# One DRAM row per partition for each expert's weights, and fewer, wider loads, in a one-core attention and mixture-of-experts kernel

## The diff under test

The host now writes each expert's weights as one array with one row for each of the 128 partitions: main, rest, and w2 behind each other. For the tile experts the 64 rest rows stand twice, for the two partition halves, so that rest is one transfer of 128 x 1024. For the slot experts the rest rows' first 512 columns belong to partitions 0 to 63 and the other 512 to partitions 64 to 127, so that rest takes 512 columns on 128 partitions instead of 1024 on 64. PE reads the third block of half g from partitions 64g to 64g+63, and DVE writes the third block of `s_T` to both partition halves (one more instruction). The slots' inputs come from bank 2 instead of bank 0.

Experts 0 to 3 come in one transfer each (128 x 5120), w1 of 4, 5 and 6 in one each (128 x 2560), every w2 of 4 to 7 in one, and w1 of 7 in two. The wait ahead of expert 3 is for `g_done` 4 instead of 5. w1 of 6 is issued behind expert 2 at `g_done` 6 instead of 7 behind the wait for the last tile, and w2 of 4 and 5 ahead of w1 of 7. PE waits for w1 of 4 to 7 as a whole ahead of `soft1(1)`, and for w2 of 4 to 7 as a whole ahead of `soft2(1)`.

```diff
         def weights_loaded(n):
-            return 16 + 64 * n
+            return 16 + 48 * n
...
+        V1N = 2 * F + F // 2
+        VN = V1N + W2N
...
+        def soft_w1(e, g, kk):
+            if kk == 2:
+                return soft_base(e)[64 * g:64 * (g + 1), 2 * F:V1N]
+            return soft_base(e)[:, g * F + kk * 512:g * F + (kk + 1) * 512]
...
-                if 0 in parts:
-                    sp.dma_start(W[:, ds(base, 2 * F)], expert(w1_main, "a p f -> (a p) f")).then_inc(weights_in, 16)
-                if 1 in parts:
-                    sp.dma_start(W[0:KD[2][1], ds(base + 2 * F, F)], expert(w1_rest, "a p f -> (a p) f")).then_inc(weights_in, 16)
-                    sp.dma_start(W[KD[2][1]:P, ds(base + 2 * F, F)], expert(w1_rest, "a p f -> (a p) f")).then_inc(weights_in, 16)
-                if 2 in parts:
-                    sp.dma_start(W[:, ds(base + W1N, W2N)], expert(w2, "a p d -> (a p) d")).then_inc(weights_in, 16)
+                rows = expert(w_rows, "a p f -> (a p) f")
+                for part_, (a, z) in enumerate(((0, 2 * F), (2 * F, W1N), (W1N, WN))):
+                    if part_ in parts:
+                        sp.dma_start(W[:, ds(base + a, z - a)], rows[:, a:z]).then_inc(weights_in, 16)
...
             def load_soft(e):
-                load_soft_w1(e)
-                load_soft_w2(e)
+                sp.dma_start(soft_base(e)[:, 0:VN], v_rows[e]).then_inc(first_soft_in, 16)
+
+            def load_soft_w1(e, a=0, z=V1N):
+                sp.dma_start(soft_base(e)[:, a:z], v_rows[e][:, a:z]).then_inc(soft_w1_in, 16)
+
+            def load_soft_w2(e):
+                sp.dma_start(soft_w2(e, 0, W2N), v_rows[e][:, V1N:VN]).then_inc(soft_w2_in, 16)
...
                     load_soft(0)
-                    sp.wait_ge(g_done, (WN + GRP * DM - 1) // (GRP * DM))
+                    sp.wait_ge(g_done, (VN + GRP * DM - 1) // (GRP * DM))
                     load_soft(3)
                 elif n == E + 1:
                     load_soft(1)
                     load_soft(2)
+                    sp.wait_ge(g_done, (VN + V1N + GRP * DM - 1) // (GRP * DM))
+                    load_soft_w1(6)
                 else:
                     load_soft_w1(4)
                     load_soft_w1(5)
-            sp.wait_ge(g_done, GROUPS - 1)
-            load_soft_w1(6)
-
-            for x in range(2):
-                sp.wait_ge(soft_h, x + 1)
-                load_soft_w1(7, (x,))
-            for x in range(2):
-                for e in range(GRP, E):
-                    load_soft_w2(e, (x,))
+            load_soft_w2(4)
+            load_soft_w2(5)
+
+            sp.wait_ge(soft_h, 1)
+            load_soft_w1(7, 0, F)
+            sp.wait_ge(soft_h, 2)
+            load_soft_w1(7, F, V1N)
+            load_soft_w2(6)
+            load_soft_w2(7)
...
             v_.tensor_tensor(s_T[0:r, 2, :], sT[0:r, 2, :], slot_inv[0:r, :], ALU.mult).then_inc(sin_ready, 1)
+            v_.tensor_tensor(s_T[r:P, 2, :], sT[0:r, 2, :], slot_inv[0:r, :], ALU.mult).then_inc(sin_ready, 1)
...
                 for g in range(2):
-                    pe.wait_ge(soft_w1_in[q][q * g], GRP * 64 // (q + 1))
+                    if q == 0:
+                        pe.wait_ge(sin_ready, g + 1)
+                        pe.wait_ge(first_soft_in, 16 * GRP)
+                    else:
+                        pe.wait_ge(soft_w1_in, 16 * (GRP + 1))
...
                 for kk in range(NF):
-                    if kk % (NF // 2) == 0:
-                        pe.wait_ge(soft_w2_in[q][q * kk // (NF // 2)], GRP * 32 // (q + 1))
+                    if q == 1 and kk == 0:
+                        pe.wait_ge(soft_w2_in, 16 * GRP)
...
+def _slot_expert_rows(w1, w2):
+    E, DM, F = w1.shape
+    main = w1[:, :2 * P].reshape(E, 2, P, 2, F // 2).transpose(0, 2, 3, 1, 4).reshape(E, P, 2 * F)
+    rest = w1[:, 2 * P:].reshape(E, DM - 2 * P, 2, F // 2).transpose(0, 2, 1, 3).reshape(E, P, F // 2)
+    return np.ascontiguousarray(np.concatenate([main, rest, _partition_rows(w2)], axis=2))
```

More of the change, by code:

```diff
@@ L44, in step, with build @@
         self.eng.wait_ge(self.sem, self.base + self.n)
-def build(nc, i_gate, f_gate, qk_rows, kvo_rows, w_gate, phi, w1_main, w1_rest, w2, v1_main, v1_rest, v2, out):
+def build(nc, i_gate, f_gate, qk_rows, kvo_rows, w_gate, phi, w_rows, v_rows, out):
     B, H, S = i_gate.shape
@@ L50, in build @@
     D = DM // H
-    F = w1_rest.shape[2]
+    F = w_rows.shape[2] * P // (3 * P + DM)
     SLOTS = phi.shape[1]
@@ L265, in weights_loaded @@
         def weights_loaded(n):
-            return 16 + 64 * n
-        W1_OF_6 = WN
+            return 16 + 48 * n
+        V1N = 2 * F + F // 2
+        VN = V1N + W2N
         def soft_base(e):
-            return {0: W[:, 2 * WN:3 * WN], 1: W[:, 0:WN], 2: arena[0][:, :], 3: ys[:, 0:WN], 4: arena[1][:, :], 5: W[:, WN:2 * WN]}[e]
-        def soft_w1(e, a, z):
-            return ys[:, W1_OF_6 + a:W1_OF_6 + z] if e == 6 else soft_base(1 if e == 7 else e)[:, a:z]
+            return {0: W[:, 2 * WN:3 * WN], 1: W[:, 0:WN], 2: arena[0][:, :], 3: ys[:, 0:VN], 4: arena[1][:, :], 5: W[:, WN:2 * WN],
+                    6: ys[:, VN:VN + V1N], 7: W[:, 0:WN]}[e]
+        def soft_w1(e, g, kk):
+            if kk == 2:
+                return soft_base(e)[64 * g:64 * (g + 1), 2 * F:V1N]
+            return soft_base(e)[:, g * F + kk * 512:g * F + (kk + 1) * 512]
         def soft_w2(e, a, z):
             if e < 6:
[L282 to L285, removed]
+                return soft_base(e)[:, V1N + a:V1N + z]
+            return soft_base(0 if e == 6 else 2)[:, a:z]
         PARTS = ((0, W1N), (W1N, WN))
@@ L301, in build @@
         weights_in = sem("weights_in")
-        soft_w1_in = [[sem("soft_w1_in_first")], [sem(f"soft_w1_in_second{x}") for x in range(2)]]
-        soft_w2_in = [[sem("soft_w2_in_first")], [sem(f"soft_w2_in_second{x}") for x in range(2)]]
+        first_soft_in, soft_w1_in, soft_w2_in = sem("first_soft_in"), sem("soft_w1_in"), sem("soft_w2_in")
         dve_chain = sem("dve_chain")
@@ L1552, in _ @@
                 o, n = KD[kk]
-                last = mm(bank[0][0:n, P + kk * SLOTS:P + (kk + 1) * SLOTS], acc[:, o:o + n], fold_w[:, :], start=True, stop=True)
+                last = mm(bank[2][0:n, P + kk * SLOTS:P + (kk + 1) * SLOTS], acc[:, o:o + n], fold_w[:, :], start=True, stop=True)
             last.then_inc(sin_tr, 1)
-            pe.wait_ge(sin_ready, 1)
+            ALL_ROWS = slice(0, P)
             def soft1(q):
                 for g in range(2):
-                    pe.wait_ge(soft_w1_in[q][q * g], GRP * 64 // (q + 1))
+                    if q == 0:
[3 more added lines that the diff above has]
+                        pe.wait_ge(soft_w1_in, 16 * (GRP + 1))
                     if q > 0:
@@ L1562, in soft1 @@
                     for kk in range(3):
-                        n = KD[kk][1]
+                        r = ALL_ROWS if kk < 2 else slice(64 * g, 64 * (g + 1))
                         for i in range(GRP):
                             e = GRP * q + i
-                            last = mm(bank[g][i * SLOTS:i * SLOTS + PER, :], s_T[0:n, kk, PER * e:PER * (e + 1)],
-                                      soft_w1(e, g * W1N // 2 + kk * 512, g * W1N // 2 + (kk + 1) * 512)[0:n], start=(kk == 0), stop=(kk == 2))
+                            last = mm(bank[g][i * SLOTS:i * SLOTS + PER, :], s_T[r, kk, PER * e:PER * (e + 1)], soft_w1(e, g, kk),
+                                      start=(kk == 0), stop=(kk == 2))
                     last.then_inc(soft_h, 1)
@@ L1646, in _token_rows, with _tile_expert_rows @@
     return np.ascontiguousarray(np.concatenate([a.reshape(a.shape[0], P, -1) for a in parts], axis=2))
-def _by_column_halves(rows, parts):
-    split = rows.reshape(rows.shape[0], rows.shape[1], parts, 2, -1).transpose(0, 1, 3, 2, 4)
-    return np.ascontiguousarray(split.reshape(rows.shape))
+def _tile_expert_rows(w1, w2):
+    rest = w1[:, 2 * P:]
+    return np.ascontiguousarray(np.concatenate(
+        [_partition_rows(w1[:, :2 * P]), np.concatenate([rest, rest], axis=1), _partition_rows(w2)], axis=2))
+def _slot_expert_rows(w1, w2):
[3 more added lines that the diff above has]
+    return np.ascontiguousarray(np.concatenate([main, rest, _partition_rows(w2)], axis=2))
 def kernel(**inputs):
@@ L1667 @@
     laid += [(name, _np.ascontiguousarray(inputs[name])) for name in _ROUTERS]
-    for first, second in _WEIGHTS:
-        a = _np.asarray(inputs[first])
-        main = _partition_rows(a[:, :2 * P])
-        laid.append((first + "_main", _by_column_halves(main, 2) if first == "moe2_w1" else main))
-        laid.append((first + "_rest", _np.ascontiguousarray(a[:, 2 * P:])))
-        laid.append((second + "_rows", _partition_rows(_np.asarray(inputs[second]))))
+    for (first, second), rows in zip(_WEIGHTS, (_tile_expert_rows, _slot_expert_rows)):
+        laid.append((first + "_w2", rows(_np.asarray(inputs[first]), _np.asarray(inputs[second]))))
```

11 lines of the change are left out of this document (1 added, 10 removed).

## The program it belongs to

```python
def _moe_ref(x, w_gate, w1, w2):          # x 3072 x 320
    logits = x @ w_gate                   # one expert of 8 for each token
    for e in range(E):
        h = np.maximum(x[mask_e] @ w1[e], 0.0)     # w1[e] 320 x 1024
        out[mask_e] = gate_w[mask_e] * (h @ w2[e]) # w2[e] 1024 x 320

def _moe2_ref(x, phi, w1, w2):
    logits = x @ phi                      # 3072 x 32 slots
    slot_input = softmax_over_tokens(logits).T @ x    # 32 x 320
    for e in range(E):                    # 4 slots of the 32 for each expert
        h = np.maximum(slot_input[e] @ w1[e], 0.0)
        slot_out[e] = h @ w2[e]
    return softmax_over_slots(logits) @ slot_out
```

## Baseline

| | |
|---|---|
| Time, median of 3 runs | 550.98 us (549.76 to 554.21) |
| The profiled execution | 553.9 us |
| Its span, first to last instruction | 552.2 us |
| PE busy | 489.9 us, 89% |
| Granted clock of TensorE, mean | 0.922 |
| Moved by DMA | 86.53 MB |

### Its profile

How to read it: one execution, slowest core, us unless ns; L and a number is a source line. 1 busy time by engine, 2 the same in 40 slices (tenths; PEclk the granted TensorE clock), 3 DMA queues, 4 the chain that set the end, 5 groups by cost and what they waited for, 6 DMA issues and landing times.

```text
span 552.2 us, 11190 instructions
## 1 busy us (share of the span) xinstructions
PE 489.9 (89%) x3917; PEld 413.4 (75%) x3917; DVE 285.8 (52%) x588; ACT 197.1 (36%) x427; POOL 329.1 (60%) x303
## 2 busy tenths in 40 slices
PE   6798999999993159999999999999998999988963
PEld 4687898888782148989898988998897988872322
DVE  7767787767875857434344344344443443432114
ACT  2534464546632303233324242333332242421003
POOL 3587877778685056579896959693594335042000
PEclk9668999999986569999999999999999999997976
DMA  8049887978720033363463425240515760019928
GB/s 225 0 154 277 270 291 220 291 256 263 242 96 24 2 95 109 108 189 130 103 192 103 144 84 163 88 158 13 166 62 186 254 199 24 1 39 276 365 121 286
DMA packets 30260, 86.53 MB, mean 157 GB/s; under 512 B 4720, under 2 KB 15072, under 8 KB 28160
## 3 DMA queue, kind: packets, MB, share of 16 engines
q1 hardware_dynamic: 23408, 75.07, 42.6%
q0 software_dynamic: 2480, 5.59, 4.0%
q10 hardware_dynamic: 4320, 5.15, 2.7%
HBM read 72.67 MB, written 8.37 MB: 147 GB/s over the span
## 4 chain that ended last, share of the span: by engine, by line
PE 60%; DVE 13%; POOL 10%; issue 9%; DMA 4%; ACT 1%; SPq 1%; another core or an unknown queue 1%; DVEq 0%; POOLq 0%; ACTq 0%
PE bank L1439 7%; PE bank L1441 6%; PE bank L1440 6%; PE bank L1422 6%; PE bank L1423 5%; PE bank L1424 5%; PE bank L1450 4%; PE bank L1317 4%; DVE ys L955 3%; DMA arena<-in_moe_w_rows_dram 3%; PE bank L1425 3%; PE bank L1426 3%; POOL hb L539 3%; PE bank L1300 2%; PE bank L1566 1%
## 5 line engine op out<-in xcount | busy, mean ns | idle before, releaser
L1439 PE MATMUL bank<-W_high,h_high 128*128 x248 | 79.5, 321 | 0.7 <-DVE h_low L1176 0.7
L653 POOL TENSOR_TENSOR W_high<-W,ones 128x3072 fp32r<-128x3072 f32 (+1 forms) x12 | 58.6, 4884 | 31.6 <-PE bank L1441 31.6
L1440 PE MATMUL bank<-W_high,h_low 128*128 x248 | 76.6, 309 | 0.0
L1441 PE MATMUL bank<-W_low,h_high 128*128 x248 | 76.5, 309 | 0.0
L620 POOL TENSOR_TENSOR W_low<-W,W_high 128x3072 fp32r<-128x3072 f32 (+1 forms) x12 | 75.2, 6269 | 0.9
L946 DVE RECIPROCAL hb<-hb 128x320 f32<-128x320 f32 x24 | 51.7, 2153 | 30.7 <-POOL hb L539 30.7
L835 ACT ACTIVATE h_high<-bank 128x512 fp32r<-128x512 f32 x62 | 33.7, 596 | 90.6 <-PE bank L1450 84.7
L665 POOL DMA_INDIRECT combine_slots<-gates,back_i x31 | 29.9, 964 | 56.3 <-ACT gates L815 24.6
L1161 DVE TENSOR_SCALAR hb<-bank 128x512 f32<-128x512 f32 x31 | 21.4, 692 | 79.5 <-PE bank L1426 79.4
L1422 PE MATMUL bank<-W_high,x_high 128*128 x124 | 52.4, 423 | 3.2 <-DVE x_high L1156 3.2
L1300 PE MATMUL bank<-ys 128*128 128x123 f32 (+2 forms) x384 | 52.2, 296 | 0.0
(11 more groups left out here) (269 smaller groups left out, 1051.5 us busy)
## 6 DMA issues: line engine op xcount, KB each, us to landing
ys<-in_kvo_rows_dram SPq DMA_DIRECT2D x24, 484.0 KB, 5.6
ys<-in_qk_columns_dram SPq DMA_DIRECT2D x24, 448.0 KB, 4.7
W<-in_moe_w_rows_dram SPq DMA_DIRECT2D x8, 1280.0 KB, 10.0
W<-in_moe_w_main_dram SPq DMA_DIRECT2D x8, 1024.0 KB, 6.1
W<-in_moe_w_rows_dram SPq DMA_DIRECT2D x8, 640.0 KB, 10.8
xs<-ys ACTq DMA_DIRECT2D x29, 160.0 KB
W<-in_moe_w_rest_dram SPq DMA_DIRECT2D x16, 256.0 KB, 6.8
W<-in_moe_w_main_dram SPq DMA_DIRECT2D x8, 512.0 KB
```

The costliest lines, as they stand in the source:

```text
L653: g.tensor_tensor(W_high[:, columns(e % 2, part_)], w, ones[:, 0:1].broadcast_to(list(w.shape)), ALU.mult).then_inc(high_ready, 1)
L1439: mm(dst, h_high[:, kk, :], high, start=(kk == 0), stop=False)
L1440: mm(dst, h_low[:, kk, :], high, start=False, stop=False)
L1441: last = mm(dst, h_high[:, kk, :], w2_at(W_low, slot, kk), start=False, stop=(kk == NF - 1))
```

## A guess before measuring

PE was busy 89% of the span, but weights of slot experts 4 to 7 set the end. 3.41 + 1.17 + 0.71 + 0.55 = 5.8 us, off the median 550.98, gives 545.2 us; range 542 to 549.

## Timing with the edit

Run time went down by 0.84%.

The changed kernel takes 546.43 us (median of 5 runs, 544.50 to 547.25), the kernel before 550.98 on the same chip (5 runs, 549.76 to 554.30). The ratio is 0.9916 with a 95% interval of 0.9886 to 0.9945, so between 0.6% and 1.1% faster. In a later series the same two kernels gave 546.15 and 552.37, a ratio of 0.9883 (0.9852 to 0.9915). The 545.2 of the prediction corresponds to 0.9895, inside both intervals.

A forecast was written before the change was run, and what follows sets the result against it.

The forecast's parts named there:

- the sum: Last stage: removed stop, faster second half of `soft2(1)`, and two later products at full clock; 5.8 us in all.
- The stop and the shorter second half: `soft2(1)`: its second half begins 3.41 us sooner without the wait for w2, and runs 1.17 us shorter at full clock.
- Part 1: Last stage's DMA queue: issuing w1 of 6 about 37 us earlier takes out 1.31 MB, priced at 5.2 us.
- the last rival: Last stage: moving w1 of 6 alone ends DMA 5.2 us sooner, enough to remove the 3.4; no chance given.
- Part 2: Last stage's w1 loads: rows on 128 partitions make one w1 cost 3.2 us instead of 5.2.
- Rival B: Ahead of `soft1(1)`: w1 stays partly slow at 4.6 us, PE waits 1.1 us, total 546.3; chance 0.20.
- The narrow place: Ahead of `soft1(1)`: PE now waits for all of w1 of 7; cost taken as 0, bounds 0 and 2 us.
- rival D: Ahead of `soft1(1)`: strided w1 rows stay slow, PE waits 6.5 us, total 555.3, slower than before; chance 0.09.
- The margin of w2 of 6 and 7: Ahead of `soft2(1)`: these weights are usable at 523.1, PE starts at 524.72, hidden by 1.6 us.
- Rival C: End of the kernel: the clock falls anyway, 1.2 us dearer, total 546.4; chance 0.08.
- The zeros: Side effects such as DVE's additional instruction, the third block on partitions 64 to 127 and attention's rest transfers: 0 each.
- Rival E: Tile stage: moving expert 3's load shortens a long pair of tiles by 1.7 us, total 543.5; chance 0.13.

The follow-up runs named there:

- Experiment 6: The changed kernel with 2.46 MB of ballast transfers behind w1 of 7, ahead of w2 of 6: 552.30 us, ratio 1.0044 to the kernel before.
- Experiment 3: The changed kernel with w1 of 6 issued after the last tile again, behind w1 of 5: 545.29 us, ratio 0.9893 to the kernel before.
- experiment 2: The kernel before, old layout and transfers, with only w2 of 4 and 5 moved ahead of w1 of 7: 554.48 us, ratio 1.0050.
- the probe: The changed kernel with groups of old-form and wide loads behind its end: 2.62 MB took 12.44 us with main and rest in turn, 8.86 us wide.
- Experiment 11: The changed kernel with load groups of differing partitions and row lengths behind its end: 1.31 MB took 5.64 to 5.97 us on 128 partitions, 8.97 to 9.34 on 64.
- experiment 5: The changed kernel with 1.15 MB of ballast behind w1 of 7, ahead of w2 of 6: 545.93 us, ratio 0.9922 to the kernel before.
- experiment 7: The changed kernel with seven idle matmuls in PE's pauses between the last tile and `soft1(0)`: 544.62 us, ratio 0.9887 to the kernel before.
- experiment 4: The kernel before with the new layout for the tile experts alone, slot experts as before: 551.20 us, ratio 1.0003.
- experiment 1: The changed kernel's layout and wide transfers with the old last-stage order and one wait for all w2: 551.19 us, ratio 0.9996 to the kernel before.

## Afterwards

### Why the prediction was right, point by point

- **The bound, and the sum.** Right to a tenth: 5.82 us at DVE's first final copy where the sum has 5.8. The stop and the shorter second half gave 4.56 (3.41 + 1.17), L1605's place 0.63 (0.71), the first final product 0.63 (0.55). That the last two misses cancel is luck, of 0.08 us. Allowing for the 1.35 us by which this execution reaches `soft1(0)` sooner, 530.86 is the 532.2 that was forecast for DVE's first final copy. Experiment 6 puts the stop back by bytes alone, and the clock falls with it.
- **From the sum to the time.** The medians differ by 4.55 us in one series and 6.2 in the other. The sum lies between; the start of `soft1(0)` varies from 498.9 to 504.4 between profiles of kernels that do the same up to there, so a single pair of medians can't tell more.
- **Part 1 failed.** "Bytes leave the last stage" took w1 of 6 as a part of the gain, and the last rival claimed that this move alone would do. Experiment 3 has it in its old place and loses nothing. What I missed: SP stops for `soft_h`, and whatever ends before that only makes the queue's idle time longer. Bytes ahead of such a wait count only beyond the idle time. What moved the end was w2 of 4 and 5, which now fill that time: I had put them in the new time line, but given them no price of their own. The last rival's 5.2 us fail at the same place. In the kernel before, w1 of 4, 5 and 6 at 251 GB/s are done at about 510.7, and w1 of 7 can bring its first bytes at 509.2 whatever is taken out ahead of it. So w1 of 6 alone could move the end of the queue by 1.5 us at most, an estimate from the earlier trace rows, against the 3.4 that PE stood. The claim that the gain hardly depends on Part 2 is wrong with it: experiment 2 has the slow w1 in the new order and loses 3.0 us. The old layout with w1 of 6 early was not run.
- **Part 2 held, and so did its price.** 5.2 against 3.2 us for one w1 were read from windows; the probe gives 1.79 us between them. By the port rule in the Trainium skill, "SBUF — State Buffer", section "Door 1: The DMA port swizzle", about 0.56 us of it was to be expected, an estimate. Experiment 11 gives 0.67: the trace agrees with the rule, and it is a third of the effect. Rival B, w1 slow for the remainder, did not come: the wide form removes all three parts at once.
- **The narrow place held.** PE waits nowhere for w1 of 7. With 1.31 MB more ahead of it (experiment 3) the weight loads wait 0.6 us, and `soft1(1)` takes 5.71 us instead of 5.53. Experiment 2 shows what it costs when w1 is slow: rival D is real, but belongs to the old form.
- **The margin of w2 of 6 and 7**: 1.6 us predicted, 2.0 measured by experiment 5. PE still reached `soft2(1)` at the same 21.71 us.
- **The clock.** Rival C, a fall in spite of the removed stop, did not occur; the granted clock is 1.00 through the final products. After stops of 4.15, 4.71 and 5.1 us it was 0.50, and after the 1.48 us of experiment 7 too; after 0.8 us it was not. Rival D had left this cost out: behind the late `soft1(1)` of experiment 2 it is 4.35 us.
- **The zeros.** The tile experts' layout (experiment 4), DVE's additional instruction and the third block on partitions 64 to 127 (the same 21.71 us) cost and gave nothing that shows.
- **Rival E.** The shorter pair of tiles did appear in the profile after, but experiments 2 and 4 have it too, with expert 3's load in its old place, so the change's new place for that load is not what shortens it. The long pair stands in one profile only. The chain there goes through two waits, 1.78 us at 417.60 and 2.91 at 419.58, whose releaser the profile does not name; what caused it stays open.

### What to carry to other kernels

Before pricing a transfer that is moved, find the issuing queue's next wait: time saved ahead of a wait is spent in it, unless other transfers are moved ahead of the wait to fill it. A layout change and an order change can each be worth nothing or less and pay only together, so test them apart and together, and keep the waits the same in all of them, which experiment 1 did not do. Where TensorE stops near the end, price the stop with the slower clock behind it: here that was 2.4 us on top of 3.4.

### What the runs showed of the hardware that was not expected

- Loads onto 64 partitions move at 196 to 209 GB/s with 2 KB rows, and hardly faster per load with 20 KB rows (8.97 us against 9.34 for 1.31 MB); on 128 partitions 2 KB pieces reach 406.
- Separate transfers of 0.5 MB and 0.13 MB in turn cost half as much again as the same bytes in two wide ones (a fixed cost of some 2.5 us for a group, 2 x 5.64 less 8.70, set aside: 9.9 against 6.4 us).
- Seven idle matmuls in pauses of 0.5 to 1.1 us keep the granted clock at 1.00 and shorten the next block from 7.5 to 5.64 us.
- A pause of 1.48 us (experiment 7) was followed by a granted clock of 0.50 and a block of 6.00 us instead of 4.51; one of 0.79 us (experiment 5) was not.
